# A recurrence and two gated products on one core: the first chunk loaded in halves by batch, the second tree moved to VectorE

### Which function is being tuned?

```python
for t in range(S):
    cur = np.einsum('bhd,bhe->bhde', u[None] * kt, vt)
    y[:, :, t] = np.einsum('bhd,bhde->bhe', rt, state + cur)
    state = wt[:, :, :, None] * state + np.einsum('bhd,bhe->bhde', kt, vt)
...
xn = x / np.sqrt(np.mean(x * x, axis=-1, keepdims=True) + 1e-06) * rms_g
g = xn @ w_gate                                  # 1536 x 384 by 384 x 1536
x = (g / (1 + np.exp(-g)) * (xn @ w_val)) @ w_out
...
out = ((x @ w_a) * (x @ w_b)) @ w_out2
```

### What was edited?

The loads of r, k and w of chunk 0 are cut in two by batch, each half with a semaphore of its own, and u * k is made by batch. The first level's waits on TensorE, GpSimd and VectorE are by batch. The tree's first step for chunk 0 moves behind both updates of r, and the whole tree of chunk 1 goes from GpSimd to VectorE, behind slot 13 of the lead-in. The transposes of k, their copies and the state products stand in earlier slots; the first state is copied by ScalarE instead of VectorE. The weights split in the lead-in are fewer (high parts 4 instead of 6, low parts 3 instead of 5), the first warming is 11 matmuls instead of 16, and that behind the state products 6 instead of 8 at the lead-in's end. The load of k for chunk 1 goes ahead of three weight loads.

```diff
-FIRST = dict(diag=(9, None), r_flat=(None, None), k_token=19, kt_copy=(21, 21), state=22, attend=16, evict=(17, 18),
-             sums=(None, None), s_update=29, mean=18, inverse=20, newton=22, norm=24, split=25, bonus=29)
+FIRST = dict(diag=(9, None), r_flat=(None, None), attend=16, k_token=17, evict=(17, 18), kt_copy=(19, 19),
+             sums=(None, None), mean=18, inverse=20, state=21, s_update=22, newton=22, norm=24, split=25, bonus=28)
...
-WARM_FIRST, WARM_LEVEL, WARM_TAIL, WARM_BETWEEN = 16, 3, 0, 8
+WARM_FIRST, WARM_LEVEL, WARM_TAIL, WARM_BETWEEN = 11, 3, 0, 6
...
-EARLY_HI = {0: (0, 1, 2, 3), 17: (4,), 19: (5,)}
-EARLY_LO = {13: (0, 1, 2, 3), 28: (4,)}
-FIRST_HI = {0: (6, 7), 1: (8, 9), 2: (10,), 5: (11, 12), 6: (13,), 7: (14, 15), 8: (16,), 9: (17,)}
-FIRST_LO = {0: (5,), 1: (6,), 2: (7,), 3: (8,), 4: (9, 10), 5: (11,), 6: (12, 13), 7: (14,), 8: (15,), 9: (16,),
+EARLY_HI = {0: (0, 1, 2, 3)}
+EARLY_LO = {13: (0,), 28: (1, 2)}
+FIRST_HI = {0: (4, 5), 1: (6, 7), 2: (8,), 3: (9,), 4: (10,), 5: (11, 12), 6: (13,), 7: (14, 15), 8: (16,), 9: (17,)}
+FIRST_LO = {0: (3,), 1: (4,), 2: (5, 6), 3: (7,), 4: (8, 9), 5: (10,), 6: (11, 12), 7: (13, 14), 8: (15,), 9: (16,),
             10: (17,)}
+NEXT_TREE = 13
...
+            def load_first(c):
+                g = slice(c * PAIRS, (c + 1) * PAIRS)
+                for half in (1, 0):
+                    if c == 0 and half == 0:
+                        sp.wait_ge(zeroed, 1)
+                    sp.dma_start(rr[HALF[half], half, g], r_t[0, half * D:(half + 1) * D, g])\
+                      .then_inc(r_first[c], 16)
+                sp.dma_start(ww[:, g], w_t[0, :, g]).then_inc(w_first[c], 16)
...
-            for s in range(RAW_SLOTS, RAW_SLOTS + 3):
-                raw_load(s)
             load_k(1)
-            for s in range(RAW_SLOTS + 3, NSTEPS):
+            for s in range(RAW_SLOTS, NSTEPS):
                 raw_load(s)
...
                 for c in range(B):
+                    if li == 0:
+                        pool.wait_ge(w_first[c], 16)
                     update_k(0, li, c)
-            build_tree(1)
...
+            def first_state():
+                act.wait_ge(u_done, B)
+                act.wait_ge(pool_set, 3)
+                up = a_ps[1][:, 0:B * PAIRS * D].rearrange("p (g e) -> p g e", g=B * PAIRS)
+                both = st.rearrange("p c g e -> p (c g) e")
+                for rows in HALF:
+                    last = nc.scalar.activation(both[rows, :, rows], up[rows], ACT.Copy)
+                last.then_inc(s_upd, B)
...
+            act.dma_start(kk[:, 0:PAIRS], k_t[0, :, 0:PAIRS]).then_inc(k_first[0], 16)
             act.dma_start(ucol[:], u_col).then_inc(u_in, 16)
-            act.dma_start(kk, k_t[0]).then_inc(k_in, 16)
             act.dma_start(consts[:], shape_consts).then_inc(consts_in, 16)
+            act.dma_start(kk[:, PAIRS:], k_t[0, :, PAIRS:]).then_inc(k_first[1], 16)
...
-                if li == 0 and c == 0:
-                    dve.wait_ge(w_in, 16 * (q + 1))
-                    if q == 0:
-                        double_products(nc.vector, LEVELS[0]).then_inc(tree_done, 1)
...
                     update_r(q, li, c)
+                if q == 0 and li == 0 and c == B - 1:
+                    double_products(nc.vector, LEVELS[0]).then_inc(tree_done, 1)
...
+            def build_second_tree():
+                dve.wait_ge(w_in, 16)
+                dve.wait_ge(k_upd, update_n(0, NL - 1, B - 1))
+                for n, L in enumerate(LEVELS):
+                    if n:
+                        dve.wait_ge(tree_done, NL + n)
+                    double_products(nc.vector, L).then_inc(tree_done, 1)
...
                 for n in EARLY_LO.get(k, ()):
                     split_lo(n)
+                if k == NEXT_TREE:
+                    build_second_tree()
...
                 if q == 0 and k == plan(q)["state"]:
                     for c in range(B):
                         state_product(q, c)
+                    keep_warm(WARM_BETWEEN)
...
             for k in range(SLOTS):
                 attention(0, k)
-            keep_warm(WARM_BETWEEN)
```

More of the change, by code:

```diff
@@ L238, in build @@
         w_in, k_in, r_in = sem("w_in"), sem("k_in"), sem("r_in")
+        w_first, k_first, r_first = ([sem(f"{name}_first{c}") for c in range(B)] for name in "wkr")
         v_in, u_in, g_in = sem("v_in"), sem("u_in"), sem("g_in")
@@ L393, in _ @@
         def _(sp):
+            def load_first(c):
[6 more added lines that the diff above has]
+                sp.dma_start(ww[:, g], w_t[0, :, g]).then_inc(w_first[c], 16)
             def load_w(q):
[L396 to L399, removed]
+                sp.wait_ge(r_upd, r_update_n(q - 1, 0, B - 1))
+                sp.wait_ge(k_upd, update_n(q - 1, 0, B - 1))
+                sp.wait_ge(tree_done, NL * (q - 1) + 1)
                 sp.dma_start(ww, w_t[q]).then_inc(w_in, 16)
@@ L404, in load_r @@
                     sp.wait_ge(r_flat_done, chunk_n(q - 2, B - 1))
-                elif q:
+                else:
                     sp.wait_ge(lev_done, level_n(0, NL - 1, B - 1))
                 for half in (1, 0):
-                    if q == 0 and half == 0:
-                        sp.wait_ge(zeroed, 1)
                     sp.dma_start(rr[HALF[half], half], r_t[q, half * D:(half + 1) * D])\
@@ L438, in raw_load @@
                   .then_inc(raw1_in[s], 16)
[L440 to L443, removed]
+            for c in range(B):
+                load_first(c)
+            for c in range(B):
+                sp.wait_ge(k_first[c], 16)
+                sp.wait_ge(w_first[c], 16)
             for s in range(RAW_SLOTS - 2):
@@ L449, in _ @@
             sp.dma_start(v_wide[0], v_first[:, 0]).then_inc(v_first_in[0], 16)
-            sp.wait_ge(w_in, 32)
+            sp.wait_ge(w_in, 16)
             sp.wait_ge(lev_done, level_n(0, 0, B - 1))
@@ L509, in build_tree @@
             def build_tree(q):
-                pool.wait_ge(w_in, 16 * (q + 1))
+                pool.wait_ge(w_in, 16 * q)
                 pool.wait_ge(r_upd, r_update_n(q, 0, 0) - 1)
@@ L523, in update_k @@
                 nc.gpsimd.tensor_tensor(e, e, tot, ALU.mult).then_inc(k_upd, 1)
-            pool.wait_ge(w_in, 16)
             for li in range(NL):
@@ L529, in _ @@
                 for c in range(B):
+                    if li == 0:
+                        pool.wait_ge(w_first[c], 16)
                     update_k(0, li, c)
-            build_tree(1)
-            pool.wait_ge(tree_done, 2 * NL)
             pool.wait_ge(u_done, B)
@@ L538, in _ @@
                     build_tree(q)
+                else:
+                    pool.wait_ge(tree_done, 2 * NL)
                 for li in range(NL):
@@ L626, in attention @@
                     square(q, c)
[L627 to L630, removed]
                 if k == plan(q)["inverse"]:
@@ L633, in attention, with bonus_first @@
                     nc.scalar.activation(square_sum, inv, ACT.Abs_reciprocal_sqrt).then_inc(root_done, 1)
+                if q == 0 and k == plan(q)["state"]:
+                    nc.scalar.activation(hid[:, 0, 0:1], ones[:, 0:1], ACT.Silu)
+                if q == 0 and k == plan(q)["s_update"]:
+                    first_state()
+                if k == plan(q)["bonus"] and q < NQ - 1:
+                    bonus_k(q + 1)
                 if k in range(plan(q)["split"], plan(q)["split"] + KD):
                     split_x_hi(q, k - plan(q)["split"])
-            def bonus_k(q):
[L639 to L643, removed]
+            def first_state():
[6 more added lines that the diff above has]
+                last.then_inc(s_upd, B)
+            def bonus_first(c):
+                act.wait_ge(k_first[c], 16)
+                act.wait_ge(u_in, 16)
+                for p in range(PAIRS if c else PAIRS // 2):
+                    last = nc.scalar.activation(ku[:, c * PAIRS + p, :], kk[:, c * PAIRS + p, :],
+                                                ACT.Copy, scale=ucol[:, p:p + 1])
+                last.then_inc(ku_done, 1)
+            def bonus_k(q):
+                act.wait_ge(k_in, 16 * q)
+                act.wait_ge(lev_done, level_n(q - 1, 0, B - 1))
                 if q == 1:
                     act.wait_ge(u_done, B)
-                for p in range(PAIRS if q else PAIRS // 2):
+                for p in range(PAIRS):
                     last = nc.scalar.activation(ku[:, p:B * PAIRS:PAIRS, :], kk[:, p:B * PAIRS:PAIRS, :],
@@ L682, in copy_out @@
                       .then_inc(half_copied if n < NQ else o_copied, 1)
+            act.dma_start(kk[:, 0:PAIRS], k_t[0, :, 0:PAIRS]).then_inc(k_first[0], 16)
             act.dma_start(ucol[:], u_col).then_inc(u_in, 16)
-            act.dma_start(kk, k_t[0]).then_inc(k_in, 16)
             act.dma_start(consts[:], shape_consts).then_inc(consts_in, 16)
+            act.dma_start(kk[:, PAIRS:], k_t[0, :, PAIRS:]).then_inc(k_first[1], 16)
             act.wait_ge(ones_set, 1)
```

(34 more changed lines are left out.)

### What does the profiler show before the change?

One profiled execution on the slowest core, in us unless ns is written; L12 is line 12 of the kernel. 1 busy time (PEld: TensorE's weight loads), 2 busy tenths in 40 slices (PEclk: granted clock), 3 DMA queues, 4 the chain that ended last, 5 costly groups with the idle time before them and its releaser, 6 DMA issues.

```text
span 574.3 us, 13916 instructions
## 1 busy us (share of the span) xinstructions
PE 553.8 (96%) x5966; PEld 488.5 (85%) x5966; DVE 300.8 (52%) x557; ACT 234.5 (41%) x509; POOL 102.4 (18%) x132
## 2 busy tenths in 40 slices
PE   7889999999999999999999999999999999999997
PEld 7787898898989888988899998888888888888886
DVE  6989777946693769368634676312232212312211
ACT  2562864364345535552753565211232221321122
POOL 5945221540252036104300000000000000000000
PEclk9889999999999999999999999999999999999999
DMA  7562360121102110210005600000001000010001
GB/s 209 185 188 69 100 155 1 36 62 35 33 4 62 35 35 2 65 33 4 2 8 229 266 2 1 0 1 0 1 0 56 1 1 0 2 55 1 0 1 55
DMA packets 10621, 28.64 MB, mean 50 GB/s; under 512 B 1760, under 2 KB 4672, under 8 KB 9792
## 3 DMA queue, kind: packets, MB, share of 16 engines
q1 hardware_dynamic: 10160, 27.17, 15.0%
q10 hardware_dynamic: 400, 0.58, 0.4%
HBM read 24.90 MB, written 2.36 MB: 47 GB/s over the span
## 4 chain that ended last, share of the span: by engine, by line
PE 79%; DVE 12%; issue 4%; ACT 3%; POOL 1%; DVEq 0%; ACTq 0%; POOLq 0%
PE g_ps L1099 8%; PE v_ps L1099 8%; PE g_ps L1100 8%; PE g_ps L1101 8%; PE v_ps L1101 7%; PE v_ps L1100 7%; PE o_ps L1105 7%; PE o_ps L1100 4%; PE o_ps L1101 4%; PE o_ps L1099 4%; PE o_ps L1106 3%; DVE arena L758 2%; PE g_ps L1142 2%; PE a_ps L976 2%; DVE diag L778 2%
## 5 line engine op out<-in xcount | busy, mean ns | idle before, releaser
L914 DVE TENSOR_TENSOR hid<-v_ps,hid 128x256 f32<-128x256 f32 (+1 forms) x108 | 55.4, 513 | 192.4 <-PE v_ps L1101 172.8
L715 ACT ACTIVATE h_both<-hid 128x256 fp32r<-128x256 f32 (+1 forms) x108 | 52.8, 488 | 172.9 <-DVE hid L914 169.1
L1099 PE MATMUL g_ps<-x_hi,w_hi 128*128 128x256 f32 (+1 forms) x324 | 105.0, 324 | 2.7 <-ACT hid L699 2.1
L1099 PE MATMUL v_ps<-x_hi,w_hi 128*128 128x256 f32 (+1 forms) x324 | 105.2, 325 | 0.0
L1100 PE MATMUL g_ps<-x_lo,w_hi 128*128 128x256 f32 (+1 forms) x324 | 103.1, 318 | 0.0
L1100 PE MATMUL v_ps<-x_lo,w_hi 128*128 128x256 f32 (+1 forms) x324 | 103.0, 318 | 0.0
L1101 PE MATMUL g_ps<-x_hi,w_lo 128*128 128x256 f32 (+1 forms) x324 | 103.0, 318 | 0.0
L1101 PE MATMUL v_ps<-x_hi,w_lo 128*128 128x256 f32 (+1 forms) x324 | 103.0, 318 | 0.0
L699 ACT ACTIVATE hid<-g_ps 128x256 f32<-128x256 f32 (+1 forms) x108 | 49.0, 453 | 123.6 <-PE g_ps L1101 123.2
L523 POOL TENSOR_TENSOR arena<-arena 112x256 f32<-112x256 f32 x82 | 75.3, 931 | 112.8 <-PE a_ps L976 100.2
L924 DVE TENSOR_TENSOR h_both<-hid,h_both 128x256 fp32r<-128x256 f32 (+1 forms) x108 | 59.2, 548 | 46.4 <-ACT h_both L715 46.1
(11 more groups left out here) (97 smaller groups left out, 694.5 us busy)
## 6 DMA issues: line engine op xcount, KB each, us to landing
x<-wts SPq DMA_DIRECT2D x18, 384.0 KB, 3.5
arena<-wts SPq DMA_DIRECT2D x6, 1152.0 KB, 11.8
arena<-w_t SPq DMA_DIRECT2D x6, 448.0 KB, 3.9
arena<-r_t SPq DMA_DIRECT2D x12, 192.0 KB, 3.7
arena<-k_t SPq DMA_DIRECT2D x5, 448.0 KB, 4.9
arena<-v_s SPq DMA_DIRECT2D x5, 384.0 KB, 3.4
out<-x SPq DMA_DIRECT2D x4, 384.0 KB, 3.4
arena<-v_first SPq DMA_DIRECT2D x2, 384.0 KB, 4.3
```

What stands on the lines that cost most here:

```text
L715: nc.scalar.activation(h_part(i, h_hi), hid[:, i % 2, 0:width(n)], ACT.Copy)\
L914: nc.vector.tensor_tensor(both, v_ps[:, 0:width(n)], both, ALU.mult).then_inc(hid_done, 1)
L1099: nc.tensor.matmul(o, w_hi[w][:, f], hi, start=start, stop=False)
```

### What were the times without the change?

| what | before |
|---|---|
| median of three runs | 575.12 us |
| profiled execution, its own time | 576.13 us |
| its span in the trace | 574.3 us |
| TensorE busy | 553.8 us (96%) |
| VectorE busy | 300.8 us (52%) |
| ScalarE busy | 234.5 us (41%) |
| GpSimd busy | 102.4 us (18%) |
| mean granted clock of TensorE | 0.994 |

### What was predicted before the run?

Short operations waiting for one another on TensorE, VectorE and GpSimd were taken to bound the lead-in and first twelve steps, TensorE later. 1.2 + 0.1 + 1.1 - 0.7 = 1.7, with bonus products 2.1 us: 573.0 us, range 570.8 to 575.3.

### Faster or slower?

The kernel now needs 1.1% more time.

The changed kernel takes 581.66 us (median of four runs, 581.36 to 582.5), the kernel before 575.57 us beside it. The ratio is 1.0106, 95% interval 1.0085 to 1.0127: slower by 6.1 us. The profiled execution's span grew from 574.3 to 580.7 us.

What follows compares the result with a forecast made beforehand.

Steps and rivals of the forecast that it cites:

- The price of the deferred splits: First steps: two more splits left; one among the levels costs its 0.95 us in part or whole; 0.7 us charged.
- The start: Lead-in's start: with eleven warming matmuls instead of 16 the first level begins about 2.1 us sooner; 1.2 us let through.
- Half-loads should be in by then: Lead-in's start: halves of the divided loads landed when eleven warming matmuls, about 4.6 us, are done.
- The middle: Ahead of the mean's inverse on VectorE: second tree replaces all but one of four weight splits; 0.4 us left.
- The end: Lead-in's end: warming runs earlier and gate products can follow the x splits one by one; 1.1 us gained.
- the state copies on ScalarE: Lead-in, ahead of the x splits: they take 0.3 us of the middle's 0.4 us gain.
- ScalarE's earlier bonus products: A small share added to the sum of 1.7 us, making 2.1 us.
- The way to the other side: TensorE idles after shortened warming, its clock falls, VectorE's extra splits delay weights: 577.5 us; slower by over 0.5% given 0.10.

### Why was the prediction wrong?

The prediction was 573.0 us, 570.8 to 575.3; the kernel took 581.66. The main cause is the moved weight splits: high parts on ScalarE and low parts on VectorE that were made in the lead-in, and now stand in the first chunk's steps. With their tables alone put into the kernel before (and the load of k for the next chunk ahead of three weight loads, as they need it), it took 578.89 us against 575.73. The lag, by which a step's gate activation starts later than in the kernel before, grew in that run by 3.60 us between steps 1 and 9 of the first chunk; in the changed kernel it grew by 3.64 there, and with the tables put back by 0.06. The divided loads come second: with them made whole, the lag at step 1 went from +1.28 to -1.51 us, but the clock of TensorE and pauses of it changed in that run too, so their own share is not settled.

- **The price of the deferred splits (forecast 0.7 us, measured 3.64): this is the step that failed.** The forecast counted two low parts on VectorE, called one of them free, and did not follow the high parts to ScalarE at all. Each weight has two halves of work on two engines. Two high parts went into steps 3 and 4, where the chain of waits is on ScalarE: 0.84 us each, whole on the path. With one of them moved a step ahead, to where ScalarE afterwards waited 4.5 us for VectorE anyway, the jump into step 4 was 0.90 instead of 1.83 us. The other half of that jump is the second low part on VectorE (0.95 us later at the split of h). The second high part gave the jump into step 5, 0.75 us. And a second low part in step 7, in a stretch which the forecast took to be paced by TensorE, stood ahead of the next chunk's mean inverse: 1.13 us. TensorE is over 90% busy there by the page, and still all of it was paid, since the inverse's chain had no slack.
- **The start (forecast 1.2 us gained): wrong in sign.** "Half-loads should be in by then" was assumed, and no row bore it. The first batch did start 1.5 us sooner, but the second batch's first level began at 9.78 us instead of 8.58, because the second half of k was used at 8.40 us and its product with u then took ScalarE 1.28 us. In the four kernels with divided loads that half was used at 7.72 to 8.40 us and the level began at 9.10 to 9.78; in the four with whole loads k was used from 5.19 to 5.95 us and the level began by 8.92. The second half was also issued later, at 2.15 us behind u and the constants, where the whole of k was issued at 1.19. The first attention products came 1.7 us later. Of this 0.95 us is a pause of TensorE that waits for nothing the profile shows: in another execution with the same lead-in (one high part moved, later on) it was missing, and they came only 0.6 us late, at 26.59. With whole loads they came at 26.03 us, about as before. The tree step on VectorE stands behind both batches, so the later half sets the time. The Trainium skill says in "DMA: Bandwidth & Descriptors", section "Issuing engines are not separate DMA queues", that loads issued from several engines run on the same 16 DMA engines and interleave. The traces agree: the second half of k, issued at 2.15 us on ScalarE's queue, was used at 8.40 us, and w of the first batch, issued at 2.31 on SyncE's, at 8.45.
- **The middle (forecast 0.4 us gained by the low parts and tree): right.** From the first attention products to the inverse it took 5.15 us instead of 5.58. The inverse had stood behind four low parts on VectorE and now waits for TensorE's sums. The seven steps of the tree took 2.36 us on VectorE, against an estimate of 2.5 to 3.
- **The end (forecast 1.1 us gained, less 0.3 for the state copies on ScalarE): right, then lost to the clock.** From the inverse to step 0's activation it took 6.75 us instead of 7.62, 0.87 gained. But the clock was 0.51 from 38 to 41 us, the 1.2 GHz level, and the lag rose by 0.86 us into step 1. With 16 and 12 warming matmuls instead of 11 and 6 the clock was 1.00 there and the lag fell by 0.25 instead; with the short warming and whole loads it was 1.00 too, and the lag fell by 0.26.
- **ScalarE's earlier bonus products (0.4 us, the step from 1.7 to 2.1 in the sum):** this term had no row behind it, and nothing bears it out. The products of u and k for the next chunk began at 37.89 us, and at 37.57 before.
- **The way to the other side** named an idle TensorE, a falling clock and late splits, at 577.5 us. The low clock and the splits did take part, though the splits cost by standing in the chain of VectorE and ScalarE, not by coming late themselves; the late half of k was not in it. It was priced 4 us short and given one chance in ten.
- Some 1.4 us of the span are in neither account. They come after step 24, 1.1 us of them in two jumps, and in one of these TensorE pauses for 0.35 us between instructions that wait for nothing the profile shows. The kernels of the experiments have 0 to 0.9 us there. What sets them is open.

The lead-in's reordering was not worthless: with whole loads it stood 1.5 us ahead of the kernel before at step 1. But this was won in part by not making the weight splits in the lead-in. With whole loads and with the splits in the lead-in it was 1.77 us behind: the four low parts and the tree on VectorE then queued ahead of the inverse, and the clock was 0.51 again from 38 to 41 us. The two parts can't be had together by putting things back.

### What carries over to other kernels?

Work moved out of a lead-in has to be priced on every engine it uses, at the place where it lands: find there what ends the chain of waits, not which engine is busiest over the span. A load cut in two is worth it only if what waits for the second half can wait; look at when the last byte is needed, and read from the trace whether the halves land sooner at all. A shorter warming saves nothing while the data isn't there: look up when the first level's data lands, and read the granted clock of what follows.

### What did the hardware show that was not expected?

- Halves did not land in half the time. In the DMA view of the first 9 us the whole loads are 656 packets and the divided ones 1039, both 1.44 MB. The issue lines of before, and of after, with the size of each and the time to landing (a median where there are several):

```profile
arena<-k_t ACTq DMA_DIRECT2D x1, 448.0 KB, 4.0
arena<-w_t SPq DMA_DIRECT2D x1, 448.0 KB, 5.8
```

```profile
arena<-k_t ACTq DMA_DIRECT2D x2, 224.0 KB, 4.8
arena<-w_t SPq DMA_DIRECT2D x2, 224.0 KB, 6.0
```

  A half of w took 6.0 us where the whole took 5.8. Over the four traces with halves and the four with whole loads, a half of w took 5.3 to 6.0 us and the whole 5.8 to 6.3, a half of k 4.5 to 4.8 and the whole 4.0 to 4.7. In all of them the second half of k was used at 7.72 us or later, and the whole of k at 5.95 us or sooner. The Trainium skill ("DMA: Bandwidth & Descriptors", section "Bandwidth") advises to batch transfers into large ones, and a load cut in two points the same way here.
- TensorE waited 2.4 us for k ahead of 9.78 us, and its granted clock was then 0.53 from 10 to 14 and 0.50 from 14 to 20 us. In two more executions with the same first warming the clock was 0.50 from 10 to 14. With five more warming matmuls at the start it waited 2.1 us at the same place, and the clock was 1.00 from 10 to 14; this is one trace. The Trainium skill ("TensorE: Matmul & The Clock Gate", section "What's actually happening") has the clock follow from how busy the engine has recently been; these rows agree.
- One TensorE pause of 1.58 us with nothing to wait for that the profile shows, in the midst of sixteen matmuls, came in a kernel whose matmuls up to there are those of the kernel before, where the same sixteen had a pause of 0.21 us. In the kernel with the longer warming it was 0.49. In each of these traces a packet on the instruction queue came within 3 us ahead of the pause, and so it was for the 0.95 us in the changed kernel; but other such packets had no pause behind them, so a cause is not shown.
